# Attention, a top-1 mixture of experts and a dense pair in one kernel: the routing of the first batch to expert 0 moved into the attention loop

### What is the reference?

```python
# q, k, v: (2, 8, 576, 64); f: (2, 8, 576); all float32
scores = q @ k.T / 8 + decay(f)                 # causal
x = softmax(scores) @ v                         # -> (1152, 512): 2 x 576 tokens, 8 heads x 64
logits = x @ w_gate                             # 8 experts
expert_idx = argmax(logits); gate_w = softmax(logits)[expert_idx]
# each expert takes its tokens in order, at most capacity = 288
h = maximum(disp @ w1[e], 0); y = h @ w2[e]     # (288, 512) -> (288, 1024) -> (288, 512)
out[i] = gate_w[i] * y[expert_idx[i], pos[i]] if keep[i] else 0
h2 = out @ w_in                                 # (1152, 512) @ (512, 2048)
g = where(h2 >= 1, h2, where(h2 <= -1, 0, (h2 + 1) ** 2 / 4))
return g @ w_out                                # (1152, 512)
```

### What was edited?

The first batch's five tiles are routed by themselves in steps 25 to 38 of the attention loop (`route_early`): VectorE takes their logits, one-hots, gates and places, TensorE counts them in step 28 (`e_before`), ScalarE and VectorE make `sx` and `sel` of these tiles between attention steps. Behind the last output TensorE selects these five tiles for column blocks 0 and 1, in the place of `spin(12, 3)`; then it makes the counts of all ten tiles, selects the five tiles for blocks 2 and 3, in the place of `spin(4, 3)`, and then the second batch's five tiles for all four blocks. VectorE still makes the routing of all ten tiles behind attention, but `sel` and `sx` of the second batch alone. ScalarE scales five of the ten `xr` tiles before the high parts of expert 0's tokens and five after. Expert 0's tokens get a buffer of their own, `xe0`, which lies over `x_t`, so the memset of `x_t`'s padding waits until the first products of expert 0 are done; loads of `x_sorted` wait for the selection, and the transposes of `x_sorted` come later among the second products of expert 0 and more spread out. The diff shows changed lines with little context.

```diff
@@ -104,7 +104,9 @@
         pt2 = sb("pt2", [P, 2, NT, G2], F32, att)
-        spare = sb("spare", [P, 7424], F32, att)
+        sx_a = sb("sx_a", [P, NT, 2, DM], F32R, att)
+        sel_a = sb("sel_a", [P, NT, CAP], F32R, att)
+        pre = sb("pre", [P, 864], F32, att)
@@ -131,10 +133,13 @@
         route = ExitStack()
+        small = sb("small", [P, 16, TILES * E], F32, route)
+        sel_b = sb("sel_b", [P, NT, CAP], F32R, route)
+        sb("under_a", [P, 9184], F32, route)
+        sx_b = sb("sx_b", [P, NT, 2, DM], F32R, route)
         xr = sb("xr", [P, TILES, XW], F32, route)
-        small = sb("small", [P, 16, TILES * E], F32, route)
-        sx = sb("sx", [P, TILES, 2, DM], F32R, route)
-        sel = sb("sel", [P, TILES, CAP], F32R, route)
+        sb("under_x", [P, 408], F32, route)
+        xe0 = sb("xe0", [P, KD, 2, CAP], F32R, route)
@@ -318,8 +324,12 @@
-        SORT_AT = {(0, 3): [0, 1], (1, 3): [2, 3], (2, 3): [4, 5], (3, 3): [6, 7], (7, 0): [8]}
+        SORT_AT = {(2, 1): [0], (2, 3): [1], (3, 1): [2], (3, 3): [3], (4, 0): [4], (5, 0): [5], (6, 0): [6], (7, 0): [7], (5, 1): [8]}
         Y_AT = 3
+        EARLY = PAIRS // 2 + 1
+        EARLY_SX = [32, 33, 35, 37, 38]
+        EARLY_SEL = [30, 32, 35, 35, 37]
+        ROWS_FIRST = 5
@@ -336,6 +346,20 @@
+
+        def sx(i):
+            return sx_a[:, i] if i < NT else sx_b[:, i - NT]
+
+        def sel(i):
+            return sel_a[:, i] if i < NT else sel_b[:, i - NT]
+
+        e_shifted, e_expo = pre[:, 0:NT * E], pre[:, NT * E:2 * NT * E]
+        e_pick9 = pre[:, 2 * NT * E:NT * (3 * E + 1)].rearrange("p (t e) -> p t e", t=NT)
+        e_best, e_pmax, e_total, e_gate, e_off, e_place = (pre[:, NT * (3 * E + 1 + j):NT * (3 * E + 2 + j)] for j in range(6))
+        e_before = bank(7, NT * E, 2 * 2 * XC)
+
+        def e_tiles(a):
+            return a.rearrange("p (t e) -> p t e", t=NT)
@@ -399,6 +423,8 @@
             sp.wait_ge(x_out, 16 * TILES)
+            sp.wait_ge(starts_sb, 1)
+            sp.wait_ge(x0_ps, KD)
@@ -470,6 +496,8 @@
+            pool.wait_ge(x_out, 16 * TILES)
+            pool.wait_ge(h_ps, KF)
@@ -671,6 +699,12 @@
                             pe.wait_ge(xl_sb, 2 * (p - 1))
+                        if p == EARLY:
+                            pe.wait_ge(e_onehot, 1)
+                            mm(e_before, tri_b[:], onehot[:, 0:NT, :].rearrange("p t e -> p (t e)"), start=True, stop=False)
+                            for d in range(1, NT):
+                                mm(e_before[:, d * E:], ones_b[:], onehot[:, 0:NT - d, :].rearrange("p t e -> p (t e)"),
+                                   start=False, stop=(d == NT - 1))
@@ -697,7 +731,20 @@
-            spin(12, 3)
+            def select(i, part, blocks):
+
+                pe.wait_ge(sx_hi if part == 0 else sx_lo, i + 1)
+                if part == 0:
+                    pe.wait_ge(sel_sb, i + 1)
+                for kk in blocks:
+                    last = mm(bank(4 + kk, CAP), sx(i)[:, part, P * kk:P * kk + P], sel(i),
+                              start=(i == 0 and part == 0), stop=(i == TILES - 1 and part == 1))
+                    if i == TILES - 1 and part == 1:
+                        last.then_inc(x0_ps, 1)
+
+            for part in range(2):
+                for i in range(NT):
+                    select(i, part, (0, 1))
@@ -708,23 +755,13 @@
             last.then_inc(r_ps, 1)
-            spin(4, 3)
-
-            def select(i, part):
-
-                pe.wait_ge(sx_hi if part == 0 else sx_lo, i + 1)
-                if part == 0:
-                    pe.wait_ge(sel_sb, i + 1)
-                for kk in range(KD):
-                    last = mm(bank(4 + kk, CAP), sx[:, i, part, P * kk:P * kk + P], sel[:, i],
-                              start=(i == 0 and part == 0), stop=(i == TILES - 1 and part == 1))
-                    if i == TILES - 1 and part == 1:
-                        last.then_inc(x0_ps, 1)
...
             for part in range(2):
-                for i in range(TILES):
-                    select(i, part)
+                for i in range(NT):
+                    select(i, part, (2, 3))
+            for part in range(2):
+                for i in range(NT, TILES):
+                    select(i, part, range(KD))
@@ -760,7 +797,7 @@
                         s, c = slots[kk // 2], FF * (kk % 2) + P * m
-                        last = expert_product(m % 4, WIDTH[e], s[:, 0, c:c + P], s[:, 1, c:c + P], xe[:, kk],
+                        last = expert_product(m % 4, WIDTH[e], s[:, 0, c:c + P], s[:, 1, c:c + P], (xe if e else xe0)[:, kk],
@@ -899,6 +936,15 @@
+            def rows(i):
+                b, t = divmod(i, NT)
+                return xl[:, b * HEADS:(b + 1) * HEADS, t, 0:D]
+
+            def select_hi(i, gate):
+                act.wait_ge(gates, i // NT + 1)
+                A.activation(sx(i)[:, 0].rearrange("p (h d) -> p h d", h=HEADS), rows(i), ACT.Copy,
+                             scale=gate[:, i:i + 1]).then_inc(sx_hi, 1)
@@ -913,6 +959,11 @@
                     cut_hi(*EARLY_HI[n])
+                if n == NT * EARLY + 3:
+                    act.wait_ge(e_steps, 3)
+                    A.activation(e_expo, e_shifted, ACT.Exp).then_inc(e_exp, 1)
+                if n in EARLY_SX:
+                    select_hi(EARLY_SX.index(n), e_gate)
@@ -922,14 +973,6 @@
             A.activation(small[:, 2, :], small[:, 1, :], ACT.Exp).then_inc(r_exp, 1)
-            def rows(i):
-                b, t = divmod(i, NT)
-                return xl[:, b * HEADS:(b + 1) * HEADS, t, 0:D]
-
-            def select_hi(i):
-                A.activation(sx[:, i, 0].rearrange("p (h d) -> p h d", h=HEADS), rows(i), ACT.Copy,
-                             scale=small[:, 5, i:i + 1]).then_inc(sx_hi, 1)
@@ -937,15 +980,16 @@
-            act.wait_ge(gates, 1)
-            for i in range(TILES):
-                select_hi(i)
-            for i in range(TILES):
+            for i in range(NT, TILES):
+                select_hi(i, small[:, 5, :])
+            for i in range(ROWS_FIRST):
+                scaled_rows(i)
+            for kk in range(KD):
+                act.wait_ge(x0_ps, kk + 1)
+                A.activation(xe0[:, kk, 0], bank(4 + kk, CAP), ACT.Copy).then_inc(x0_hi, 1)
+            for i in range(ROWS_FIRST, TILES):
...
             act.wait_ge(xr_a, TILES)
-            for kk in range(KD):
-                act.wait_ge(x0_ps, kk + 1)
-                A.activation(xe[:, kk, 0], bank(4 + kk, CAP), ACT.Copy).then_inc(x0_hi, 1)
@@ -1127,6 +1171,62 @@
+            e_done = [0]
+
+            def early(ins):
+                e_done[0] += 1
+                ins.then_inc(e_steps, 1)
+                dve.wait_ge(e_steps, e_done[0])
+
+            def compare(i, place):
+                V.tensor_scalar(sel(i), slot_f[:], place[:, i:i + 1], None, ALU.is_equal).then_inc(sel_sb, 1)
+
+            def rows(i):
+                b, t = divmod(i, NT)
+                return xl[:, b * HEADS:(b + 1) * HEADS, t, 0:D]
+
+            def select_lo(i, gate):
+                dve.wait_ge(sx_hi, i + 1)
+                V.scalar_tensor_tensor(out=sx(i)[:, 1].rearrange("p (h d) -> p h d", h=HEADS), in0=rows(i),
+                                       scalar=gate[:, i:i + 1],
+                                       in1=sx(i)[:, 0].bitcast(F32).rearrange("p (h d) -> p h d", h=HEADS),
+                                       op0=ALU.mult, op1=ALU.subtract).then_inc(sx_lo, 1)
+
+            def route_early(n):
+
+                logits, pick = lg[:, 0:NT, :], e_pick9[:, :, 0:E]
+                at = n - NT * EARLY
+
+                def spread(a):
+                    return a.unsqueeze(2).to_broadcast([P, NT, E])
+
+                if at == 0:
+                    V.memset(e_pick9[:, :, E:E + 1], 0.5)
+                    dve.wait_ge(xl_sb, HEADS)
+                    V.tensor_reduce(logits, xl[:, 0:HEADS, :, D:XC].rearrange("p h t e -> p t e h"), AX_X, ALU.add
+                                    ).then_inc(r_first, 1)
+                    dve.wait_ge(r_first, 1)
+                    early(V.reduce_max(e_best, logits, AX_X))
+                if at == 1:
+                    early(V.tensor_tensor(pick, logits, spread(e_best), ALU.is_equal))
+                    early(V.tensor_tensor(e_tiles(e_shifted), logits, spread(e_best), ALU.subtract))
+                if at == 2:
+                    early(V.tensor_tensor(pick, pick, erank[:, 0:NT, :], ALU.mult))
+                    early(V.reduce_max(e_pmax, e_pick9, AX_X))
+                    V.tensor_tensor(onehot[:, 0:NT, :], pick, spread(e_pmax), ALU.is_equal).then_inc(e_onehot, 1)
+                    dve.wait_ge(e_onehot, 1)
+                    early(V.tensor_scalar(e_off, onehot[:, 0:NT, 0], -4096.0, 4096.0, ALU.mult, ALU.add))
+                if at == 5:
+                    dve.wait_ge(e_exp, 1)
+                    early(V.reduce_sum(e_total, e_tiles(e_expo), AX_X))
```

(40 more changed lines are left out.)

### What does the profiler show before the change?

The page is one execution under the profiler, slowest core; times in us unless marked ns, Lnnn a source line. Parts: engine busy times, 40 slices in busy tenths (PEclk is TensorE's granted clock), DMA queues, the critical chain, the costliest instruction groups (busy, mean ns, idle before and its releaser), DMA issues. The chain is left out here.

```text
span 535.9 us, 8995 instructions
## 1 busy us (share of the span) xinstructions
PE 523.9 (98%) x3366; PEld 455.5 (85%) x3366; DVE 318.0 (59%) x655; ACT 286.5 (53%) x579; POOL 35.1 (7%) x53
## 2 busy tenths in 40 slices
PE   8999999999999999999999999999999999999994
PEld 4566666667899999999999999899999999999993
DVE  4556666769656988865747474866434443354341
ACT  4677777756646786563636273666333333333340
POOL 5000000000722000000000000000002000020002
PEclk9999999999999999999999999999999999999998
DMA  5967674100688466556263622543001000010001
GB/s 116 249 164 212 194 227 136 24 1 1 218 290 305 136 214 220 199 190 236 78 236 83 234 79 79 158 124 112 0 2 59 2 0 1 0 60 1 0 2 59
DMA packets 51100, 63.01 MB, mean 118 GB/s; under 512 B 30512, under 2 KB 30544, under 8 KB 51056
## 3 DMA queue, kind: packets, MB, share of 16 engines
q1 hardware_dynamic: 48448, 57.38, 34.2%
q0 software_dynamic: 1520, 4.75, 2.4%
q10 hardware_dynamic: 1088, 0.30, 0.3%
HBM read 57.65 MB, written 4.77 MB: 116 GB/s over the span
## 5 line engine op out<-in xcount | busy, mean ns | idle before, releaser
L303 DVE TENSOR_TENSOR slot<-stage,slot 128x1024 fp32r<-128x1024 f32 x80 | 95.7, 1221 | 15.7 <-ACT slot L296 15.4
L1033 ACT ACTIVATE act_t<-ps,half 128x384 f32<-128x384 f32 x48 | 27.9, 581 | 108.9 <-PE ps L809 108.9
L296 ACT ACTIVATE slot<-stage 128x1024 fp32r<-128x1024 f32 x80 | 81.8, 1053 | 5.2 <-DMA stage<-in_moe_w_dram 3.3
L1394 DVE SCALAR_TENSOR_TENSOR act_t<-act_t 128x384 f32<-128x384 f32 x48 | 26.8, 558 | 91.1 <-ACT act_t L1033 91.1
L807 PE MATMUL ps<-y_t,slot 128*128 128x384 f32 x192 | 64.8, 338 | 0.0
L809 PE MATMUL ps<-y_t,slot 128*128 128x384 f32 x192 | 64.6, 336 | 0.0
L808 PE MATMUL ps<-y_t,slot 128*128 128x384 f32 x192 | 64.4, 336 | 0.0
L818 PE MATMUL ps<-slot,g_t 128*128 128x512 f32 x144 | 56.7, 394 | 0.7 <-DVE g_t L1387 0.7
L819 PE MATMUL ps<-slot,g_t 128*128 128x512 f32 x144 | 56.6, 393 | 0.0
L820 PE MATMUL ps<-slot,g_t 128*128 128x512 f32 x144 | 56.0, 389 | 0.0
L990 ACT ACTIVATE hid<-ps 128x288 fp32r<-128x288 f32 (+3 forms) x64 | 24.7, 386 | 54.0 <-PE ps L749 53.8
(11 more groups left out here) (193 smaller groups left out, 1077.1 us busy)
## 6 DMA issues: line engine op xcount, KB each, us to landing
stage<-in_moe_w_dram SPq DMA_DIRECT2D x32, 1024.0 KB, 5.4
cb<-c_scratch SPq DMA_DIRECT2D x7, 576.0 KB, 4.6
stage<-in_moe_w_in_dram SPq DMA_DIRECT2D x6, 512.0 KB, 3.8
stage<-in_moe_w_out_dram SPq DMA_DIRECT2D x6, 512.0 KB, 3.6
x_sorted<-x_scratch SPq DMA_DIRECT2D x9, 258.0 KB, 4.6
q_nat<-in_q_dram SPq DMA_DIRECT2D x16, 128.0 KB, 2.6
v_nat<-in_v_dram SPq DMA_DIRECT2D x16, 128.0 KB, 2.5
cb<-c_scratch SPq DMA_DIRECT2D x14, 144.0 KB, 4.9
```

What stands on the lines that cost most here:

```text
L296: nc.scalar.activation(s[:, 0, at], stages[n_buf][:, at], ACT.Copy).then_inc(w_hi, 1)
L303: nc.vector.tensor_tensor(s[:, 1, at], stages[stage_of(g)[0]][:, at], s[:, 0, at].bitcast(F32), ALU.subtract).then_inc(w_lo, 1)
```

### How fast was the old version?

| | us |
|---|---|
| median of 3 runs | 537.65 |
| lowest, highest | 537.0, 537.77 |
| the profiled execution's own time | 537.88 |
| its span | 535.9 |

### What was predicted before the run?

The prediction took TensorE to set the pace where the change acts. Its terms, -4.0 + 0.9 + 0.1 = -3.0 us, gave 534.6 us, range 533.0 to 537.2.

### Did it help?

Faster: a run takes 0.7% less time than it did.

The changed kernel takes 533.78 us (median of 4 runs, 533.64 to 534.07) against 537.71 us before (537.0 to 537.85, 4 runs): ratio 0.993, 95% interval 0.9913 to 0.9947, or 3.9 us less. The profiled execution's span fell from 535.9 to 532.3 us.

A forecast was written before the change was run, and what follows sets the result against it.

The forecast's parts named there:

- The shorter stretch: Last output to expert 0's first product: forty selection products move to where TensorE spins; 14.5 us, 4.0 us less.
- VectorE doesn't undo this: Behind attention: VectorE, with five low parts instead of ten, is done by about 134 us, last selection at 135.
- Attention: In attention: added engine work mostly fits, but in-order queues delay some maxima and exponentials by up to 0.7 us; 0.9 us back.
- Behind: Expert 1's weight load still follows scatter and sorted loads, while TensorE arrives 4 us earlier; 0.1 us lost.
- The strongest way to the other side: In attention: added VectorE and ScalarE work delays maxima and exponentials TensorE awaits; nearly all 7 us shows, 540.5 us.

### Why was the prediction right, and where its sizes were off?

The forecast was 534.6 us, 3.0 us less than before; measured were 533.78 us, 3.9 us less. The main cause of the gain is in the stretch from attention's last output to expert 0's first product. It fell from 18.50 to 13.82 us, 4.68 us, because the first batch's parts were made in attention and TensorE used them where it had run products that nobody reads. Attention gave 1.10 us of it back and expert 0 0.23 us. These three make 3.35 us in the profiles; the 3.9 us between the medians have a 95% interval of 2.8 to 4.7 us, so the rest is not shown to come from the change.

**The shorter stretch (forecast -4.0 us, measured -4.68).** The forecast moved 40 of the 80 selection products into TensorE's unread products and kept their price, 0.162 us, read as the distance of starts before the change. This is the term that was mis-sized. That distance was the pace of the engines that made the parts: ScalarE's high parts follow one another by 0.62 us and VectorE's low parts by 0.66 us, for four products each. With the routing of the first batch in attention, but all 80 products still behind the counts and the unread products back, the 80 ended 10.95 us after they began instead of 13.04, 0.14 us each; that kernel took 535.95 us. So two mechanisms carry the gain where the forecast had one: parts made in advance shorten the stretch by 2.61 us, products in place of unread ones by a further 2.07 us. The forecast gave the second one everything: its 4.0 us are the unread products and the wait between them.

**The forecast's "VectorE doesn't undo this" (VectorE done at 134 us, TensorE's last selection at 135).** In shape this was wrong. VectorE was done at 134.75 us, as forecast if attention's delay is added, but TensorE, faster than forecast, had to wait for its low parts: 0.50 us ahead of the last 20 products, which then ran at 0.17 us each. With the second batch's low parts cut to a quarter of their columns the stretch was 0.71 us shorter, and the kernel took 532.99 us. The two errors, a price too high and a limit overlooked, partly cancelled; that the forecast came so close is luck to that extent.

**Attention (forecast +0.9 us, measured +1.10).** The size was nearly right. Up to 122.0 us VectorE was busy about 5 us longer and ScalarE about 3 us longer, where 7 and 3.4 were forecast. The mechanism was right for VectorE and not shown for ScalarE. With the first batch's low parts an eighth as wide (0.28 instead of 0.74 us each), attention was only 0.51 us longer than before; with its high parts an eighth as wide it stayed 1.11 us longer; the two were not made small together. The low parts stand in VectorE's queue ahead of scaling, copies and maxima. TensorE's wait for one maximum near 107 us grew from 0.22 to 0.88 us, and was 0.41 us with the small low parts. Another 0.40 us had been lost before the first part was made, when only the small routing operations, the count products and one compare had been added; which of them it was, was not taken apart.

**Behind (forecast +0.1 us, measured +0.23).** The mechanism was the forecast one: the sorted loads started at 149.4 us, 0.7 us earlier than before, while expert 0 began 3.85 us earlier. Expert 1's weights landed last, and ScalarE waited 2.2 us for them where it had waited 1.1. TensorE felt it at expert 1's first product, which had to wait for the low part of expert 1's tokens; VectorE made that behind the cuts of the late weights:

```profile
161.00 1.06 ACT L302 ACTIVATE slot<-stage 128x1024 fp32r<-128x1024 f32 x1 [2.18 <-DMA stage<-in_moe_w_dram]
163.90 1.22 DVE L309 TENSOR_TENSOR slot<-stage,slot 128x1024 fp32r<-128x1024 f32 x1
165.11 0.83 DVE L1409 TENSOR_TENSOR xe<-x_t,xe 128x656 fp32r<-128x656 f32 x1
166.00 0.42 PE L782 MATMUL ps<-xe,slot 128*128 128x328 f32 x1
```

That low part ended 29.65 us after expert 0's start, and TensorE needs 29.48 us when nothing holds it up. With the first batch's low parts an eighth as wide it ended after 29.32 us and expert 0 took 29.48 us, so there the loss was gone. Why the weights landed 0.3 us sooner in that kernel, counted from expert 0's start, is open.

**What the forecast left out.** The order of ScalarE's work ahead of expert 0 is part of the gain. With all ten row tiles scaled ahead of the high parts of expert 0's tokens, instead of five before and five behind, the kernel took 538.06 us, as much as before the change. ScalarE then delayed expert 0 by 2.36 us, and TensorE, idle for 3.05 us, ran at half clock in what followed, which cost another 2.29 us in expert 0 (2.52 us against the 29.48 us of an expert 0 that nothing holds up). The forecast's sum has no term for this order. The transposes that come later and the late memset were not tried by themselves.

**The strongest way to the other side** (all of VectorE's 7 us on TensorE's path, 540.5 us) had the right place and a sixth of the size: VectorE had room for most of it.

### What carries over to other kernels?

Before the distance between products is taken as their price, see who makes their operands: if the makers' pace fits the distance, moving products gains less and making operands earlier gains more than it seems. When work moves off a stretch, lay out the chain of each engine that is left there anew, since the next limit may be a microsecond away. And when idle time of a vector engine is filled, the place in its queue matters more than the sum: 2.3 us of VectorE's low parts cost 0.59 us here, because they stood ahead of a maximum that TensorE waited for, while 1.9 us of ScalarE's high parts cost nothing.

### What did the runs show of the hardware?

In the kernel with all ten row tiles scaled first, a wait of 3.05 us on TensorE cost another 2.3 us behind it. There TensorE's last product before the wait ended at 135.2 us. The granted clock was 1.00 from then to 137.0 us, 0.50 from 137.1 to 143.8 us, with TensorE busy from 138.2 us on, and 1.00 again from 143.9 us; expert 0's first three products took 0.58, 0.44 and 0.44 us by their records where they take 0.37, 0.29 and 0.29 us at full clock. In the changed kernel, with waits of 0.5 and 0.7 us in the same place, the clock stayed at 1.00. The Trainium skill, "TensorE: Matmul & The Clock Gate", section "What's actually happening", gives the clock two levels, 1.2 and 2.4 GHz, and calls the lower one the default that activity releases. The records of this run agree: they show 1.00 and 0.50 only (a stretch with 0.66 holds both), a fall while TensorE stood still and a return while it worked.

The same selection products stood 0.162 us apart behind the engines that make their parts and 0.14 us apart when the parts were ready. In expert 0, 12 products of the same width take 1.59 us, 0.1325 us each; why the selection's take 0.14 is not shown.
